# Linear attention before two expert layers: fp32 products in halves of 64 stationary columns, and GpSimd rounding the key pieces

**Trace summary.** The page is one execution under the profiler, slowest core; times in us unless marked ns, Lnnn a source line. Parts: engine busy times, 40 slices in busy tenths (PEclk is TensorE's granted clock), DMA queues, the critical chain, the costliest instruction groups (busy, mean ns, idle before and its releaser), DMA issues.

```text
span 866.5 us, 14288 instructions
## 1 busy us (share of the span) xinstructions
PE 833.6 (96%) x5141; PEld 764.4 (88%) x5141; DVE 368.6 (43%) x763; ACT 267.5 (31%) x525; POOL 301.9 (35%) x284
## 2 busy tenths in 40 slices
PE   6999999999399999999999999999999999999996
PEld 6999999999288888788888888898999989899995
DVE  4554567879654444444454445222221212223120
ACT  6666566665232222431222240011111112111111
POOL 3344234342257926990565487101000010000101
PEclk9999999999599999999999999999999999999998
DMA  4633513422266533732333352121001010000000
GB/s 136 200 102 96 189 49 123 146 75 73 71 210 217 173 122 127 286 134 110 122 123 122 123 206 62 26 61 38 25 25 49 13 48 24 36 12 0 37 1 36
DMA packets 47628, 82.96 MB, mean 96 GB/s; under 512 B 9104, under 2 KB 21648, under 8 KB 46800
## 3 DMA queue, kind: packets, MB, share of 16 engines
q1 hardware_dynamic: 32944, 39.25, 14.2%
q10 hardware_dynamic: 10464, 31.46, 10.1%
q0 software_dynamic: 4160, 11.43, 4.1%
HBM read 66.11 MB, written 16.01 MB: 95 GB/s over the span
## 4 chain that ended last, share of the span: by engine, by line
PE 88%; DVE 4%; DMA 4%; POOL 1%; issue 1%; ACT 1%; SPq 0%; POOLq 0%; ACTq 0%; DVEq 0%
PE up L750 9%; PE up L752 9%; PE up L751 9%; PE kv L563 7%; PE hp L695 5%; PE hp L697 5%; PE hp L696 5%; PE yp L719 5%; PE yp L717 5%; PE yp L718 5%; PE nd L615 5%; PE pj L538 2%; PE ht L705 2%; PE op L766 2%; PE op L768 2%; PE op L767 2%
## 5 line engine op out<-in xcount | busy, mean ns | idle before, releaser
L425 POOL TENSOR_TENSOR w<-raw,w 128x512 fp32r<-128x512 f32 x144 | 181.3, 1292 | 86.6 <-ACT w L880 86.6
L880 ACT CAST w<-raw 128x512 fp32r<-128x512 f32 x144 | 80.3, 617 | 191.9 <-DMA raw<-w 164.9
L512 POOL DMA_INDIRECT out<-os_,tag_s x18 | 17.5, 972 | 298.9 <-ACT os_ L986 298.9
L750 PE MATMUL up<-yh,w 128*128 128x384 f32 x288 | 96.8, 336 | 0.9 <-DVE yl L1279 0.9
L752 PE MATMUL up<-yh,w 128*128 128x384 f32 x288 | 96.4, 335 | 0.0
L751 PE MATMUL up<-yl,w 128*128 128x384 f32 x288 | 96.3, 334 | 0.0
L1309 DVE TENSOR_TENSOR m<-up,m 128x384 f32<-128x384 f32 x36 | 20.1, 557 | 174.4 <-PE up L752 174.4
L695 PE MATMUL hp<-w,xh 128*128 x200 | 81.3, 406 | 4.2 <-DVE xl L1234 2.2
L971 ACT COPY m<-up 128x384 f32<-128x384 f32 x36 | 17.4, 482 | 211.0 <-PE up L752 211.0
L717 PE MATMUL yp<-w,hh 128*128 x200 | 80.4, 402 | 0.0
L697 PE MATMUL hp<-w,xh 128*128 x200 | 79.2, 396 | 0.0
(11 more groups left out here) (220 smaller groups left out, 1705.8 us busy)
## 6 DMA issues: line engine op xcount, KB each, us to landing
raw<-w ACTq DMA_DIRECT2D x24, 1024.0 KB, 7.0
raw<-w SPq DMA_DIRECT2D x8, 1024.0 KB, 5.7
ys<-yo SPq DMA_DIRECT2D x25, 256.0 KB, 3.6
raw<-wx ACTq DMA_DIRECT2D x6, 1024.0 KB, 6.2
kr<-kx SPq DMA_DIRECT2D x24, 192.0 KB, 3.0
vs<-v SPq DMA_DIRECT2D x24, 192.0 KB, 2.6
qr<-qx SPq DMA_DIRECT2D x18, 256.0 KB, 2.9
xd<-xo SPq DMA_DIRECT2D x18, 256.0 KB, 2.0
```

The source lines that it names most:

```text
L425: nc.gpsimd.tensor_tensor(half(m, LO)[:, cols], fetched(m)[:, cols], half(m, HI)[:, cols], ALU.subtract).then_inc(w_low, 1)
L750: nc.tensor.matmul(into, up_weight(HI, fm, k, j), yh[odd][:, k, :], start=k == 0, stop=False)
```

**Timings so far.**

| what | before |
|---|---|
| median time of 3 runs | 868.0 us (866.94 to 873.79) |
| the profiled execution's own time | 868.26 us |
| its span | 866.5 us |
| TensorE matmuls, busy | 833.6 us, 96%, 5141 instructions |
| TensorE weight loads, busy | 764.4 us, 88% |
| VectorE busy | 368.6 us, 43% |
| ScalarE busy | 267.5 us, 31% |
| GpSimd busy | 301.9 us, 35% |
| mean granted TensorE clock | 0.984 |

**Reference program.**

```python
def _attn_ref(q, k, v, w_phi):            # q, k, v: (4, 8, 576, 64); w_phi: (64, 128)
    def phi(x):
        proj = np.einsum('bhsd,df->bhsf', x, w_phi)
        proj = proj - np.max(np.abs(proj), axis=-1, keepdims=True)
        return np.concatenate([np.exp(proj), np.exp(-proj)], axis=-1)
    q_p, k_p = (phi(q), phi(k))
    kv = np.einsum('bhsf,bhsd->bhfd', k_p, v)
    z = np.sum(k_p, axis=2)
    num = np.einsum('bhsf,bhfd->bhsd', q_p, kv)
    den = np.einsum('bhsf,bhf->bhs', q_p, z)[..., None] + 1e-06
    return num / den
# x = heads side by side (2304 tokens x 512)
# expert layer: argmax over x @ emb, then relu(x @ w1[e]) @ w2[e], times a gate
# last layer: max(x @ w1, x @ w2, x @ w3) @ w_out
```

**Modification.** Three kinds of products (`kv`, `ke`, `nd`) are issued as two products each, of 64 stationary columns, which write partitions 0 to 63 and 64 to 127 of the same output; the two sides take turns. The middle query tile, which used halves before (all products of one side, then all of the other), takes turns as well. The rounding of key pieces 2 to 23 goes from ScalarE to GpSimd, ahead of GpSimd's subtraction of the same piece.

```diff
--- before.py
+++ after.py
@@ -54,6 +54,7 @@
     UPP = UNITS * CH // T
     MID = CH // 2
     HALF = P // 2
+    SIDES = (slice(0, HALF), slice(HALF, P))
     VC = HD + 1
     VE = VC + E
     KSTEPS = UNITS * CH // 2
@@ -392,7 +393,15 @@
 
         @block.gpsimd
         def _(pool):
+            def k_high(i):
+                pool.wait_ge(k_in[i % KR], 16 * (i // KR + 1))
+                if i >= KR:
+                    pool.wait_ge(projected, (i - KR + 1) * THIRD)
+                nc.gpsimd.tensor_copy(kh[:, i % KR], kr[:, i % KR]).then_inc(k_hi, 1)
+
             def k_low(i):
+                if i >= 2:
+                    k_high(i)
                 pool.wait_ge(k_hi, i + 1)
                 nc.gpsimd.tensor_tensor(kl[:, i % KR], kr[:, i % KR], kh[:, i % KR], ALU.subtract).then_inc(k_split, 1)
 
@@ -554,14 +563,16 @@
                             features = kp[:, s % 3, sg, 2 * i + h, :]
                             bank = kv[u % 2][h]
                             if c == MID:
-                                into = bank[:, sg * 2 * VC:(sg + 1) * 2 * VC]
+                                cols = slice(sg * 2 * VC, (sg + 1) * 2 * VC)
                                 values = vm[:, h].rearrange("p b c -> p (b c)")
                             else:
                                 b = 0 if c < MID else 1
-                                into = bank[:, (sg * 2 + b) * VC:(sg * 2 + b + 1) * VC]
+                                cols = slice((sg * 2 + b) * VC, (sg * 2 + b + 1) * VC)
                                 values = vs[:, c, h * VC:(h + 1) * VC]
-                            last = nc.tensor.matmul(into, features, values, start=c == 0 and sg == 0,
-                                                    stop=c == CH - 1, skip_group_check=True)
+                            for rows in SIDES:
+                                last = nc.tensor.matmul(bank[rows, cols], features[:, rows], values,
+                                                        start=c == 0 and sg == 0, stop=c == CH - 1,
+                                                        skip_group_check=True)
                     last.then_inc(kv_acc, 1)
 
             def kv_turn(u):
@@ -580,8 +591,9 @@
                 for b in range(2):
                     for sg in range(2):
                         n = (b * 2 + sg) * 2 * E
-                        last = nc.tensor.matmul(ke[:, n:n + 2 * E], kts[:, b, sg, :], embc[:, u % KD, :],
-                                                start=True, stop=True)
+                        for rows in SIDES:
+                            last = nc.tensor.matmul(ke[rows, n:n + 2 * E], kts[:, b, sg, rows], embc[:, u % KD, :],
+                                                    start=True, stop=True)
                 last.then_inc(ke_done, 1)
 
             def turn(s):
@@ -604,15 +616,13 @@
                 else:
                     pe.wait_ge(x_set, n - 1)
                 pe.wait_ge(ke_copied, g * KD + 2 * pair + 2)
-                halves = [(0 if c < MID else 1, slice(0, P))]
-                if c == MID:
-                    halves = [(0, slice(0, HALF)), (1, slice(HALF, P))]
-                for b, rows in halves:
-                    for i in range(2):
-                        for h in range(2):
-                            into = nd[n % 2][rows, (2 * i + h) * VE:(2 * i + h + 1) * VE]
-                            for sg in range(2):
-                                last = nc.tensor.matmul(into, qp[:, n % 2, sg, 2 * i + h, rows],
+                first_b, second_b = (0 if c <= MID else 1), (0 if c < MID else 1)
+                for i in range(2):
+                    for h in range(2):
+                        cols = slice((2 * i + h) * VE, (2 * i + h + 1) * VE)
+                        for sg in range(2):
+                            for b, rows in zip((first_b, second_b), SIDES):
+                                last = nc.tensor.matmul(nd[n % 2][rows, cols], qp[:, n % 2, sg, 2 * i + h, rows],
                                                         kvs[:, g * KD + 2 * pair + i, b, sg, h * VE:(h + 1) * VE],
                                                         start=sg == 0, stop=sg == 1)
                 last.then_inc(numerated, 1)
@@ -882,7 +892,6 @@
             split = 2
             for s in range(STEPS + 5):
                 while s and split < UNITS * THIRDS and split <= (2 * s + 7) // 3:
-                    k_high(split)
                     if A_SLOT + 4 <= split < A_SLOT + 4 + WC:
                         weight_high(0, split - A_SLOT - 4)
                     split += 1
```

**Estimate beforehand.** The prediction took TensorE to bound the kernel up to 148 us. From 868 us it took off 18 for the key stage and 6 for the query stage, giving 844 us, range 824 to 876.

**After the run.** The kernel now needs 3.3% less time.

| what | before | after |
|---|---|---|
| median time, runs interleaved on one chip | 870.89 us (4 runs) | 842.16 us (4 runs, 841.75 to 842.72) |
| ratio, 95% interval | | 0.9673 (0.9622 to 0.9724) |
| span of the profiled execution | 866.5 us | 840.0 us |
| TensorE matmuls, busy, instructions | 833.6 us, 5141 | 798.2 us, 6293 |
| VectorE, ScalarE, GpSimd busy | 368.6, 267.5, 301.9 us | 369.1, 255.8, 313.0 us |

The kernel is 3.3% faster. Two of the four executions of the kernel before lie at 867 to 868 us and two at 874 us, so its median here says little to the microsecond; 19 executions of it measured later have a median of 868.11 us, 26.0 us above the kernel after.

What follows compares the result with a forecast made beforehand.

Steps and rivals of the forecast that it cites:

- the sum: Attention steps of 16 products: a pair at 62 ns and not 109 saves 0.74 us per step.
- TensorE bounds both stages: Up to 148 us TensorE limits the core: busy 44.00 of 44.00 us (key stage), 64.81 of 65.00 (query stage).
- A pair costs the 62 ns of one half: In kv and nd both sides work at the same time, so a pair costs about 62 ns and not 109.
- Over some 34 of the 36 key steps the full gain: Key stage: 0.74 us less per step over some 34 steps, 25 us in all.
- The key stage gives 18 us, of 25 by the plain sum: Key stage: 25 us from shorter steps, counted as 18 because the chain through ScalarE and VectorE will show.
- the discount: Key stage: the cut from 25 to 18 us for the chain through ScalarE and VectorE.
- The query stage gives 6 us before 148 us and nothing behind: Query stage: 13 steps give 10 us, VectorE allows about 8, counted 6; after 148 us query loads leave no gain.
- The two sides run one after the other, 8 us more in nd: Rival: nd pairs cost 124 ns, 8 us more; middle kv 7 more; 883 us. Slower by over 1%: chance 0.18.
- Only the matmuls overlap and the weight loads don't, 868 us: Rival for the halves: without overlapping weight loads nothing changes, 868 us. Within 1%: chance 0.22.
- GpSimd's rounding stays hidden: Key stage: rounding adds perhaps 1 us per key piece on GpSimd, busy 13.22 of 44 us, at no cost in time.

**Why the prediction was right, and where its sizes were off.**

The prediction was 844 us, with 824 to 876 as its range; measured were 842.16 us. The main cause of the measured gain is that TensorE, which bound the attention, works on two fp32 products at once when they use different halves of its 128 stationary columns and follow each other in turn. A step of 32 such halves took 1.17 us with the sides in turn; the same 32 halves, first all of one side and then all of the other, took 1.98 us, and 16 products of 128 columns took 1.74 us. With only that order changed the kernel took 875.74 us, 0.6% slower than before. The Trainium skill, in "TensorE: Matmul & The Clock Gate", Part 3 on packing small matmuls, says that several products can run concurrently in the array when they are given different tile positions; the 1.17 against 1.98 us agrees.

That the total came out within 2 us is in part luck: the key stage's 25 us were cut to 18 for waits that did not come, while a cost that the sum left out, 0.24 us in each of 28 plain steps, was about as large.

Point by point:

- **TensorE bounds both stages.** Right for the kernel before. It was busy 44.00 of 44 us in the key stage, and moving the rounding alone to GpSimd, which took ScalarE from 30.56 to 26.95 of 44 us, left 867.68 us against 868.11.
- **A pair costs the 62 ns of one half.** Right inside a group of halves: a pair starts 63 ns behind the one before with 73 moving columns and 58 ns with 65, where full products were 112 ns apart. But a step gained 0.65 us (kv) and 0.57 us (nd) by the chain where 0.74 was said.
- **What the sum left out.** Going from full products to halves and back costs time in each step, and the sum put that at nothing. The first halves start 209 ns behind the last full product in place of 120, the second pair 108 ns behind the first in place of 56, the first full product 152 in place of 83, and the next one 223 in place of 203: about 0.24 us a key step. With it a plain key step went from 2.50 to 1.98 us and a plain query step from about 2.94 to 2.52.
- **Over some 34 of the 36 key steps the full gain.** Too many: only 28 are plain. In the eight steps with the middle chunk half of the products have 130 moving columns and gained nothing (111 against 112 ns), and the step went from 2.49 to 2.39 us. On the other side the embedding products, 0.85 us a unit before, took 0.42.
- **The key stage gives 18 us, of 25 by the plain sum.** Up to the first nd product it gave 19.0 us. The reason given for the discount, waits in the chain through VectorE and ScalarE, was the step that failed: TensorE still worked 43.31 to 44.00 of 44 us, and its only wait from 66 to 90 us was 0.6 us for values from memory. What stood in its place: 28 plain steps x 0.52 = 14.6 us, the embedding products of seven units x 0.43 = 3.0, eight middle steps x 0.10 = 0.8 and 1.0 for an earlier start of the first kv product, less the 0.6, which makes 18.8 us.
- **The query stage gives 6 us before 148 us and nothing behind.** From the first to the thirteenth nd step the kernel before took 37.35 us and the kernel after 31.61, so 5.7 us; from there to the last nd step 70.42 and 68.62 us, 1.8 us more, and the last step itself is 1.3 us shorter. The small share of the later part was foreseen, its cause only partly. The later stretch before the change was full too (47.74 of 48 us from 148 to 196 us), so the load waits on the chain did not starve TensorE.
- **What limits the query stage now.** VectorE, by the profile. After the change TensorE stood still for 3.5 us in three gaps (0.54, 1.93 and 1.02 us) that began with query loads of 3.64, 4.79 and 4.00 us, and for 5.3 us in five gaps that VectorE ended. SyncE issues the loads behind a store that waits for VectorE, so VectorE stands behind these gaps too; it was busy 22.36 of 24 us at the end. No run made VectorE's work shorter, so this is read from the profile and not shown by an experiment. The granted clock was 0.93 from 145 to 170 us, where it had been 1.00: behind the gap of 1.93 us it fell to 0.50, its lower level of 1.2 GHz, from 153 to 156 us, and was 1.00 again from 157 us. The nd step that began there took 1.42 us in place of 1.17. "TensorEngine Tiling (Array Packing)" of the Trainium skill, on the PSUM bottleneck, says that copying results out of PSUM may become the bottleneck once packing makes TensorE four times as fast. Here a pair is about twice as fast as a full product, and in the last 24 us VectorE spent 9.6 us on reading `pj` and 6.8 on reading `nd`, which agrees.
- **The two sides run one after the other, 8 us more in nd.** This is what the kernel with 16 halves of one side in a row showed: 8.9 us more from the first to the last nd product. Its kv steps, in runs of four, were shorter than before.
- **Only the matmuls overlap and the weight loads don't, 868 us.** Not so: each half has its own weight load, and the kernel took 842.16 us. With 16 moving columns, where there is little else than the load, a pair took 58 ns against 112.
- **GpSimd's rounding stays hidden.** Right, though the size was off: 0.505 us a piece and not about 1 us. It brings nothing that could be measured either: with ScalarE rounding again and the halves kept the kernel took 843.53 us, ratio to before 0.9683 (0.9622 to 0.9744), against 0.9673 (0.9622 to 0.9724) for the whole change.

The first and last nd steps behind these differences are from the timelines, kernel before first:

```profile
111.82 1.35 PE L615 MATMUL nd<-kvs,kp 128*128 128x73 f32 x11
...
149.17 1.90 PE L615 MATMUL nd<-kvs,kp 128*128 128x73 f32 x16
...
219.59 3.06 PE L615 MATMUL nd<-kvs,kp 128*128 128x73 f32 x16
```

The kernel after:

```profile
92.81 1.24 PE L625 MATMUL nd<-kvs,kp 128*64 128x73 f32 x32
...
124.42 1.24 PE L625 MATMUL nd<-kvs,kp 128*64 128x73 f32 x32
...
193.04 1.60 PE L625 MATMUL nd<-kvs,kp 128*64 128x73 f32 x32
```

The start of the first, thirteenth and last step stands in the first column; 149.17 - 111.82 is 37.35 us, and 124.42 - 92.81 is 31.61 us.

**What to carry to other kernels.**

Where many fp32 products with 128 stationary and few moving columns fill TensorE, issue each as two of 64 stationary columns and let the two sides take turns: with 65 and 73 moving columns the cost went from 109 to about 70 ns a product, borders included, and with 130 nothing was gained. The order is the point, since the same halves in runs of 16 on one side took 1.98 us a step, more than the 1.74 us of the whole products. Count the borders between halves and full products, 0.24 us a step here; longer groups of halves should pay them less often, which no run tested. Work out what the next engine can bear before counting the whole gain, and don't move work off an engine that no chain waits for: it moved 12 us of ScalarE's time and none of the kernel's that could be measured.

**What the runs showed of the hardware that was not expected.**

- Full fp32 products of 128 stationary columns start 112 ns apart, whether they have 16, 65, 73 or 130 moving columns. Pairs of halves with the sides in turn start 58, 58, 63 and 111 ns apart. So below some width something other than the moving columns sets the distance; that it is the weight load is likely, since it is halved with the stationary columns, but it is not shown.
- A pair with 130 moving columns costs as much as a full product (111 against 112 ns; eight of either took 1.06 us), so halves gain nothing there.
- The change between halves and full products costs about 0.24 us a group over both borders. Of this 0.14 us shows in the first `pj` product behind the halves (0.31 to 0.32 us, 0.17 before), in either order of the halves.
- At a change of side up to three products of the new side start ahead of the last ones of the old side. So kv halves in runs of four cost 46 ns each (1.48 us for 32), and nd halves in runs of 16 cost 62.
